# One core, attention then a dense layer then experts: SP's attention program also loads the first x block and the first dense weights, and the first splits are finer

## The chip, the cores and the metric

The kernel runs on one core of one Trainium2 chip. The metric is the device time of one launch in microseconds (us), the median of several runs. Engines are named TensorE (PE), VectorE (DVE), ScalarE (ACT), GpSimd (POOL) and SyncE (SP), as in the profile. SP only issues DMAs here and waits.

## The reference

Three stages in a row. First a delta-rule attention over 4 batches, 8 heads, 768 steps and head size 48: a state of 48x48 per head is read with q and updated with k, v and beta at each step. Its output, 3072 tokens of 384 numbers, is x of a dense layer with squared ReLU, and that layer's output goes through a routed layer of 8 experts.

```
for t in range(S):
    y[:, :, t] = einsum('bhd,bhde->bhe', q[:, :, t], state)
    state = state + bt * einsum('bhd,bhe->bhde', kt, vt - einsum('bhde,bhd->bhe', state, kt))
h = x @ w_in                       # 3072x384 @ 384x2048
x = (relu(h) ** 2) @ w_out         # 2048x384
# then skip_score = x @ w_skip, expert e = argmax(x @ w_gate), out = x + gate * relu(x @ w1[e]) @ w2[e]
```

## The kernel before

`program` calls three functions one after the other: `attention`, `dense` and `experts`. Each opens its own SBUF buffers, PSUM banks, semaphores and one block with a program for each of the five engines. At the end of a block all engines meet at a barrier, and the next function's programs start behind it. Buffers of one function lie where those of the function before lay.

**Attention.** NS = 12 steps, numbered s, each of two chunks (g = 0, 1) of 128 tokens of all 8 heads; the engines' programs run over t and do the stages of steps t - 2 to t + 2 side by side. The last stage of a step is its output. TensorE's `out_state` (reads qT, loaded anew for each step by SP's `load_qT`) and `out` fill a PSUM bank, ScalarE's `o_copy(s, g)` copies it to the buffer yT (L332), and SP's `store(s)` writes yT to the DRAM tensor xT (x_tiles in the rows) in four DMAs of 48 partitions, 96 KB each (L158). yT has no second buffer: `o_copy` of step s first waits until every store of step s - 1 has landed (semaphore xT_stored). SP's loop over t from 0 to 12 calls `load_k`, `load_q`, `load_v`, `load_qT(t)` and then `store(t - 1)`; in the last turns only load_qT (t = 11) and the stores are left. Then SP waits for all stores, and this is the end of its attention program:

```
            for t in range(NS + 1):
                ...
                if t >= 1:
                    load_qT(t)
                store(t - 1)
            sp.wait_ge(xT_stored, 16 * 2 * G * NS)
```

**Dense.** The 24 tiles of 128 tokens are taken in 6 blocks (tb) of 4. All matmuls are float32 products of a high and a low part (`product`: three matmuls of 128x512). So x and the weights are split first: ScalarE copies the high part (`split_x` L859 makes xh, `split_w` L851 and L853 make wi_h and wo_h), VectorE subtracts it from the raw tile (L921 xl, L915 wi_l, L916 wo_l). x of a block is one DMA of 768 KB to xraw (L781), split in KD = 3 pieces k; the weights are NF1 = 16 chunks f, each one DMA of 192 KB from w_in (L827, wi_raw) and one from w_out (L828, wo_raw), in RW = 4 raw buffers; chunk f from 4 on is loaded when chunk f - 4 is split (wl_done). The splits of the weights stay in SBUF for all blocks. In block 0 ScalarE and VectorE split x, then chunks 0 and 1, and then one more chunk ahead of each f. TensorE's `mm1(tb, f)` multiplies x by chunk f (nine matmuls, three for each k), ScalarE takes the ReLU (L871), VectorE squares (L931), both split again, and `mm2` multiplies by wo. At the start of block 0 mm1(0, 0) waits for all three pieces of xl and both parts of chunk 0:

```
                if f == 0:
                    pe.wait_ge(xl_done, tb * KD + KD)
                if first(tb):
                    pe.wait_ge(wl_done, 2 * f + 2)
```

SP's dense program loads w_sg (13.5 KB, L819, gate and skip weights), x of block 0, chunks 0 to 3, then two pieces of the experts' weights (er, L788, 512 KB each), then chunks 4 to 15, each behind its wait. er pieces are passed through ScalarE and VectorE, which split them, and stored again for the third stage (L793, L794).

Of the kernel before, what the change touches and what calls it, by code (L numbers as in the profile page):

```python
# [22 lines left out]
def attention(nc, kh, vh, qt, bt, c32, c16, cf, ch, xT, s_const):  # L23
# [6 lines left out]
    with ExitStack() as ctx:  # L30
# [33 lines left out]
        yT = sb("yT", [128, G, PAIRS, C])  # L64
# [16 lines left out]
        o_ready, o_out, xT_stored = (sem(n) for n in ("o_ready", "o_out", "xT_stored"))  # L81
# [38 lines left out]
        def _(sp):  # L120
# [49 lines left out]
            for t in range(NS + 1):  # L170
                load_k(t + 3)
                load_q(t + 2)
                load_v(t + 2)
                if t >= 1:
                    load_qT(t)
                store(t - 1)
            sp.wait_ge(xT_stored, 16 * 2 * G * NS)
# [532 lines left out]
def dense(nc, xT, w_in, w_out, w_sg, w1, w2, parts1, parts2, cf, x2, out, logits, s_const):  # L710
# [8 lines left out]
    with ExitStack() as ctx:  # L719
# [7 lines left out]
        RW = 4  # L727
        wi_raw = sb("wi_raw", [128, RW, KD, 128])
        wo_raw = sb("wo_raw", [128, RW, DM])
        wi_h, wi_l = sb("wi_h", [128, NF1, KD, 128], f32r), sb("wi_l", [128, NF1, KD, 128], f32r)  # L730
        wo_h, wo_l = sb("wo_h", [128, NF1, DM], f32r), sb("wo_l", [128, NF1, DM], f32r)
        sg = sb("sg", [128, KD, C + 1 + NE])
        xraw = sb("xraw", [128, BT, KD, 128])
# [7 lines left out]

        wi_loaded, wo_loaded = [sem(f"wi_loaded{i}") for i in range(RW)], [sem(f"wo_loaded{i}") for i in range(RW)]
        sg_loaded, x_loaded = sem("sg_loaded"), sem("x_loaded")
# [31 lines left out]
        def _(sp):  # L775
            def load_x(tb):
                if not first(tb):
                    sp.wait_ge(xl_done, tb * KD)
                    sp.wait_ge(xh_done, tb * KD)
                src = xT[tb * BT:tb * BT + BT] if isinstance(tb, int) else xT[bass.ds(tb * BT, BT)]  # L780
                sp.dma_start(xraw[:], src.rearrange("b (k p) t -> p b k t", p=128)).then_inc(x_loaded, 16)  # L781
# [37 lines left out]
            sp.dma_start(sg[:, :, C:], w_sg.rearrange("(k p) e -> p k e", p=128)).then_inc(sg_loaded, 16)  # L819
            load_x(0)  # L820
            for f in range(NF1):
                if f == RW:
                    load_e(0, 0, 0)
                    load_e(1, 0, 0)
                if f >= RW:
                    sp.wait_ge(wl_done, 2 * (f - RW) + 2)
                sp.dma_start(wi_raw[:, f % RW], w_in[:, 128 * f:128 * f + 128].rearrange("(k p) n -> p k n", p=128)).then_inc(wi_loaded[f % RW], 16)  # L827
                sp.dma_start(wo_raw[:, f % RW], w_out[128 * f:128 * f + 128, :]).then_inc(wo_loaded[f % RW], 16)  # L828
                if f >= NE and f % 2 == 0:
                    pass_e(0, f // 2 - NE // 2, 0, 0, (0, 0))  # L830
            with sp.Fori(1, KD) as tb:
# [16 lines left out]
        def _(act):  # L848
# [6 lines left out]
            def split_x(tb):  # L855
                act.wait_ge(x_loaded, tb * 16 + 16)
                act.wait_ge(h_ready, tb * NF1)
                for k in range(KD):
                    nc.scalar.activation(xh[:, :, k, :], xraw[:, :, k, :], ACT.Copy).then_inc(xh_done, 1)  # L859
# [26 lines left out]
            def body(tb):  # L886
# [3 lines left out]
                for f in range(AHEAD if first(tb) else 0):  # L890
# [21 lines left out]
        def _(dve):  # L912
# [32 lines left out]
            def body(tb):  # L945
# [3 lines left out]
                for f in range(AHEAD if first(tb) else 0):  # L949
# [24 lines left out]
        def _(pe):  # L974
# [498 lines left out]
def program(nc, kh, vh, qt, bt, w_in, w_out, w_sg, w1, w2, c32, c16, cr, out):  # L1473
# [6 lines left out]
    with ExitStack() as ctx:  # L1480
# [4 lines left out]
        attention(nc, kh, vh, qt, bt, c32, c16, cf, ch, xT, s_const)  # L1485
# [23 lines left out]
```

## Time and profile before

| | us |
|---|---|
| median of 3 runs (lowest, highest) | 1066.61 (1065.84, 1068.45) |
| time of the profiled execution | 1067.05 |
| its span, first to last instruction | 1065.2 |
| TensorE busy | 963.7 (90%), mean granted clock 0.961 |
| VectorE, ScalarE, GpSimd busy | 597.3, 490.3, 287.3 |
| DMA | 178.69 MB, mean 168 GB/s |

All times of the trace are counted from the start of the span. The profiled execution is one run: its time lies 0.44 us above the median, and 1.85 us of it lie outside the span. Attention takes the first 360 us or so, dense the time to about 800, experts the rest. A start and a duration of a DMA row of SP are those of its issue; the bytes arrive later, and a separate view gives the time from issue to landing. "PE clk" or the granted clock is 1.00 at 2.4 GHz and 0.50 at 1.2 GHz.

### The profile page before, as it was taken

The page shows a single profiled execution, that of the slowest core. Times are in us where ns is not written, and L with a number is a line of the kernel's source. Part 1 is how long each engine was busy: PE and PEld are TensorE (multiplying, and loading weights), DVE is VectorE, ACT ScalarE, POOL GpSimd, SP SyncE. Part 2 cuts the span into 40 slices and gives each one's busy share as a digit, 9 for nine tenths or more (in the row PEclk, how much of TensorE's full clock was granted, in tenths as well). Part 3 has the DMA queues.
Part 4 walks back from the last instruction along what each step waited for, and adds up shares of the span by engine and source line. Part 5 has one row for each costly group of instructions (what it writes and reads, how often), then busy time and mean ns, then how long its engine had stood idle before and what let it go on. Part 6 is the DMA issues. An engine that isn't in the chain of part 4 may idle for free. (4 is left out here: it accounts for less than half of the span.)

```text
span 1065.2 us, 23793 instructions
## 1 busy us (share of the span) xinstructions
PE 963.7 (90%) x8819; PEld 817.3 (77%) x8820; DVE 597.3 (56%) x1121; ACT 490.3 (46%) x874; POOL 287.3 (27%) x263
## 2 busy tenths in 40 slices
PE   5789999999999499999999999999981399999996
PEld 3578888888888378888888888888860288888986
DVE  6577777777775376544545445445436144444543
ACT  3466666666667355434434434443330133333332
POOL 5656666666653000000000000000001122332322
PEclk9799999999999799999999999999995699999999
DMA  6222333333211588466675665655549977771260
GB/s 145 46 46 76 77 77 76 76 77 77 62 33 32 149 277 302 169 244 218 207 237 177 222 222 192 235 198 206 209 183 349 382 264 281 264 260 50 63 237 13
DMA packets 97271, 178.69 MB, mean 168 GB/s; under 512 B 7866, under 2 KB 66546, under 8 KB 97200
## 3 DMA queue, kind: packets, MB, share of 16 engines
q1 hardware_dynamic: 93968, 170.33, 48.4%
q0 software_dynamic: 2944, 6.75, 1.9%
q8 instruction: 52, 0.85, 0.3%
q10 hardware_dynamic: 288, 0.61, 0.2%
q14 instruction: 19, 0.16, 0.0%
HBM read 111.14 MB, written 68.92 MB: 169 GB/s over the span
## 5 line engine op out<-in xcount | busy, mean ns | idle before, releaser
L931 DVE TENSOR_TENSOR g<-r 128x512 f32<-128x512 f32 x96 | 66.5, 693 | 187.8 <-ACT r L871 187.3
L871 ACT ACTIVATE r<-bank_d 128x512 f32<-128x512 f32 x96 | 57.4, 598 | 221.7 <-PE bank_d L980 221.7
L978 PE MATMUL bank_d<-xh,wi_l 128*128 128x512 f32 x288 | 116.2, 403 | 13.3 <-DVE wo_l L916 13.3
L1331 POOL MEMSET xg<- 128x393 f32 x1 | 0.4, 427 | 467.8 <-POOLq L719 467.8
L978 PE MATMUL bank_d<-gh,wo_l 128*128 128x512 f32 x288 | 114.6, 398 | 0.0
L979 PE MATMUL bank_d<-xl,wi_h 128*128 128x512 f32 x288 | 114.4, 397 | 0.0
L980 PE MATMUL bank_d<-xh,wi_h 128*128 128x512 f32 x288 | 114.2, 397 | 0.0
L980 PE MATMUL bank_d<-gh,wo_h 128*128 128x512 f32 x288 | 113.7, 395 | 0.0
L979 PE MATMUL bank_d<-gl,wo_h 128*128 128x512 f32 x288 | 113.6, 394 | 0.0
L298 ACT ACTIVATE P<-bank_a 128x512 f16<-128x512 f32 x120 | 66.9, 600 | 86.5 <-PE bank_a L575 86.5
L428 DVE TENSOR_TENSOR yh<-bank_a,ch 128x512 f16<-128x512 f32 x144 | 92.5, 683 | 20.9 <-PE bank_a L557 20.9
L407 DVE TENSOR_TENSOR aq<-bank_a,cf 128x512 f32<-128x512 f32 x96 | 61.7, 685 | 42.0 <-PE bank_a L528 40.9
L229 POOL TENSOR_TENSOR ah<-aq,cf 128x1024 f16<-128x1024 f32 x24 | 56.6, 2360 | 94.5 <-DVE aq L407 94.5
L305 ACT ACTIVATE PT<-bank_a 128x512 f16<-128x512 f32 x144 | 79.2, 615 | 5.8 <-PE bank_a L581 5.5
L978 PEld LDWEIGHTS bank_d<-xh,wi_l 128*128 128x128 f32 x288 | 54.7, 190 | 25.5 <-issue 13.5
L978 PEld LDWEIGHTS bank_d<-gh,wo_l 128*128 128x128 f32 x288 | 54.1, 188 | 15.2 <-DVE gl L935 2.5
L935 DVE TENSOR_TENSOR gl<-g,gh 128x512 fp32r<-128x512 f32 x96 | 65.8, 685 | 0.0
L1398 PE MATMUL bank_e<-w1h,xgTl 128*128 x132 | 54.8, 415 | 11.6 <-SPq L1150 10.5
L980 PEld LDWEIGHTS bank_d<-xh,wi_h 128*128 128x128 f32 x288 | 54.6, 190 | 12.8
L980 PEld LDWEIGHTS bank_d<-gh,wo_h 128*128 128x128 f32 x288 | 54.2, 188 | 12.9
L979 PEld LDWEIGHTS bank_d<-xl,wi_h 128*128 128x128 f32 x288 | 54.6, 190 | 12.0
L979 PEld LDWEIGHTS bank_d<-gl,wo_h 128*128 128x128 f32 x288 | 54.2, 188 | 12.2
(184 smaller groups left out, 2182.4 us busy)
## 6 DMA issues: line engine op xcount, KB each, us to landing
er<-w SPq DMA_DIRECT2D x48, 512.0 KB, 5.1
w_high<-eh SPq DMA_DIRECT2D x48, 512.0 KB, 2.7
w_low<-el SPq DMA_DIRECT2D x48, 512.0 KB, 3.9
w1h<-w_high SPq DMA_DIRECT2D x8, 1536.0 KB, 6.8
w1l<-w_low SPq DMA_DIRECT2D x8, 1536.0 KB, 10.5
w2h<-w_high SPq DMA_DIRECT2D x8, 1536.0 KB, 14.7
w2l<-w_low SPq DMA_DIRECT2D x8, 1536.0 KB, 18.8
x_rows<-row SPq DMA_DIRECT2D x24, 196.5 KB, 3.3
```

The lines of the kernel that those rows point to most:

```text
L229: nc.gpsimd.tensor_tensor(heads(ah[:, s % 2], g), heads(aq[:, 0], g), wide(ident, H), ALU.add).then_inc(ah_done, 1)
L298: nc.scalar.activation(even(heads(P[:, s % 2], g), l), packed(g, l), ACT.Copy).then_inc(p_out, 1)
L305: nc.scalar.activation(odd(heads(PT[:, s % 2], g), l), packed(4 + g, l), ACT.Copy).then_inc(pt_out, 1)
L407: nc.vector.tensor_tensor(aq[:, 0:2 + w:1 + w, h0:h0 + 3:2, :].rearrange("p k a t -> p a k t"), bank[:, gram_bank(s, part, hh), :].rearran ...
L428: nc.vector.tensor_tensor(even(heads(yh[:, l - 1], g), l), packed(g, l), even(ch[:, l + 1, :].unsqueeze(1), l).broadcast_to([128, H, C // ...
L871: nc.scalar.activation(r[:, f % 2], bank[:, f % 4, :], ACT.Relu).then_inc(r_done, 1)
L931: nc.vector.tensor_tensor(g[:, f % 2], r[:, f % 2], r[:, f % 2], ALU.mult).then_inc(g_done, 1)
L935: nc.vector.tensor_tensor(gl[:, f % 4], g[:, f % 2], gh[:, f % 4].bitcast(f32), ALU.subtract).then_inc(gl_done, 1)
L978: mm(dst, al, bh, start=first, stop=False)
L979: mm(dst, ah, bl, start=False, stop=False)
L980: return mm(dst, ah, bh, start=False, stop=last)
L1398: mm(dst, al, bh, start=first, stop=False)
```

## The change

A class `Handover` opens yT, wi_raw, wo_raw, sg, xraw and the semaphores of their loads and of xT's stores for attention and dense together, and has the functions that issue the loads. SP's attention program, in its turn t = 11, behind load_qT(11), issues w_sg, chunks 0 to 3 (eight DMAs) and x of block 0 (behind a wait for the stores of steps 0 to 3, which wrote those four tiles), and then goes on with store(10) and store(11). The wait for all stores is gone from its end and stands in the dense program behind the loads of chunks 4 to 15. In block 0, ScalarE and VectorE split piece k = 0 of x, then chunk 0, then pieces 1 and 2; TensorE's first mm1 waits for wi_l of chunk 0 alone and for one piece of xl ahead of each k.

```diff
+RW = 4
+class Handover:
+    def __init__(self, nc, ctx, w_in, w_out, w_sg, xT):
+        def sb(name, shape):
+            return ctx.enter_context(nc.sbuf_tensor(name, shape, mybir.dt.float32))
+        def sem(name):
+            return ctx.enter_context(nc.semaphore(name))
+        self.w_in, self.w_out, self.w_sg, self.xT = w_in, w_out, w_sg, xT
+        self.yT = sb("yT", [128, G, PAIRS, C])
+        self.wi_raw, self.wo_raw = sb("wi_raw", [128, RW, KD, 128]), sb("wo_raw", [128, RW, DM])
+        self.sg, self.xraw = sb("sg", [128, KD, C + 1 + NE]), sb("xraw", [128, BT, KD, 128])
+        self.wi_loaded, self.wo_loaded = [sem(f"wi_loaded{i}") for i in range(RW)], [sem(f"wo_loaded{i}") for i in range(RW)]
+        self.sg_loaded, self.x_loaded, self.xT_stored = sem("sg_loaded"), sem("x_loaded"), sem("xT_stored")
+    def load_sg(self, sp):
+        sp.dma_start(self.sg[:, :, C:], self.w_sg.rearrange("(k p) e -> p k e", p=128)).then_inc(self.sg_loaded, 16)
+    def load_w(self, sp, f):
+        sp.dma_start(self.wi_raw[:, f % RW], self.w_in[:, 128 * f:128 * f + 128].rearrange("(k p) n -> p k n", p=128)).then_inc(self.wi_loaded[f % RW], 16)
+        sp.dma_start(self.wo_raw[:, f % RW], self.w_out[128 * f:128 * f + 128, :]).then_inc(self.wo_loaded[f % RW], 16)
+    def load_x(self, sp, tb):
+        src = self.xT[tb * BT:tb * BT + BT] if isinstance(tb, int) else self.xT[bass.ds(tb * BT, BT)]
+        sp.dma_start(self.xraw[:], src.rearrange("b (k p) t -> p b k t", p=128)).then_inc(self.x_loaded, 16)
...
-        yT = sb("yT", [128, G, PAIRS, C])
+        yT, xT_stored = early.yT, early.xT_stored
...
@@ -173,8 +205,13 @@
                 load_v(t + 2)
                 if t >= 1:
                     load_qT(t)
+                if t == NS - 1:
+                    early.load_sg(sp)
+                    for f in range(RW):
+                        early.load_w(sp, f)
+                    sp.wait_ge(xT_stored, 16 * 2 * G * 4)
+                    early.load_x(sp, 0)
                 store(t - 1)
-            sp.wait_ge(xT_stored, 16 * 2 * G * NS)
...
@@ -774,11 +806,9 @@
         @block.sync
         def _(sp):
             def load_x(tb):
-                if not first(tb):
-                    sp.wait_ge(xl_done, tb * KD)
-                    sp.wait_ge(xh_done, tb * KD)
-                src = xT[tb * BT:tb * BT + BT] if isinstance(tb, int) else xT[bass.ds(tb * BT, BT)]
-                sp.dma_start(xraw[:], src.rearrange("b (k p) t -> p b k t", p=128)).then_inc(x_loaded, 16)
+                sp.wait_ge(xl_done, tb * KD)
+                sp.wait_ge(xh_done, tb * KD)
+                early.load_x(sp, tb)
...
@@ -816,18 +846,15 @@
             for n in range(2):
                 for j in range(BT):
                     sp.sem_inc(rows_out[n][j], 16)
-            sp.dma_start(sg[:, :, C:], w_sg.rearrange("(k p) e -> p k e", p=128)).then_inc(sg_loaded, 16)
-            load_x(0)
-            for f in range(NF1):
+            for f in range(RW, NF1):
                 if f == RW:
                     load_e(0, 0, 0)
                     load_e(1, 0, 0)
-                if f >= RW:
-                    sp.wait_ge(wl_done, 2 * (f - RW) + 2)
-                sp.dma_start(wi_raw[:, f % RW], w_in[:, 128 * f:128 * f + 128].rearrange("(k p) n -> p k n", p=128)).then_inc(wi_loaded[f % RW], 16)
-                sp.dma_start(wo_raw[:, f % RW], w_out[128 * f:128 * f + 128, :]).then_inc(wo_loaded[f % RW], 16)
+                sp.wait_ge(wl_done, 2 * (f - RW) + 2)
+                early.load_w(sp, f)
                 if f >= NE and f % 2 == 0:
                     pass_e(0, f // 2 - NE // 2, 0, 0, (0, 0))
+            sp.wait_ge(early.xT_stored, 16 * 2 * G * NS)
...
@@ -854,8 +881,11 @@
 
             def split_x(tb):
                 act.wait_ge(x_loaded, tb * 16 + 16)
-                act.wait_ge(h_ready, tb * NF1)
+                if not first(tb):
+                    act.wait_ge(h_ready, tb * NF1)
                 for k in range(KD):
+                    if k == 1 and first(tb):
+                        split_w(0)
                     nc.scalar.activation(xh[:, :, k, :], xraw[:, :, k, :], ACT.Copy).then_inc(xh_done, 1)
...
-                for f in range(AHEAD if first(tb) else 0):
+                for f in range(1, AHEAD if first(tb) else 0):
...
@@ -917,6 +947,8 @@
 
             def split_x(tb):
                 for k in range(KD):
+                    if k == 1 and first(tb):
+                        split_w(0)
                     dve.wait_ge(xh_done, tb * KD + k + 1)
                     nc.vector.tensor_tensor(xl[:, :, k, :], xraw[:, :, k, :], xh[:, :, k, :].bitcast(f32), ALU.subtract).then_inc(xl_done, 1)
...
@@ -980,13 +1012,15 @@
                 return mm(dst, ah, bh, start=False, stop=last)
 
             def mm1(tb, f):
-                if f == 0:
+                if f == 0 and not first(tb):
                     pe.wait_ge(xl_done, tb * KD + KD)
                 if first(tb):
-                    pe.wait_ge(wl_done, 2 * f + 2)
+                    pe.wait_ge(wl_done, 2 * f + (1 if f == 0 else 2))
                 if f >= 4 or not first(tb):
                     pe.wait_ge(r_done, tb * NF1 + f - 3)
                 for k in range(KD):
+                    if f == 0 and first(tb):
+                        pe.wait_ge(xl_done, k + 1)
...
@@ -1482,8 +1516,10 @@
         ch = ctx.enter_context(nc.sbuf_tensor("ch", [128, LEVELS + 2, 128], f16))
         logits = ctx.enter_context(nc.sbuf_tensor("logits", [128, NTILE, 1 + NE], f32))
         s_const = ctx.enter_context(nc.semaphore("s_const"))
-        attention(nc, kh, vh, qt, bt, c32, c16, cf, ch, xT, s_const)
-        dense(nc, xT, w_in, w_out, w_sg, w1, w2, parts1, parts2, cf, x2, out, logits, s_const)
+        with ExitStack() as both:
+            early = Handover(nc, both, w_in, w_out, w_sg, xT)
+            attention(nc, kh, vh, qt, bt, c32, c16, cf, ch, xT, s_const, early)
+            dense(nc, w1, w2, parts1, parts2, cf, x2, out, logits, s_const, early)
         experts(nc, x2, parts1, parts2, cf, cr, logits, out, s_const)
```

On **SP** the end of the attention program and the start of the dense one read so before (x_tiles is xT; a row with a branch is the end of a program or the jump to the next; L30 is the end of attention's):

```order
L158 DMA x_tiles<-yT 48x4x128 [waits o_out]
L158 DMA x_tiles<-yT 48x4x128
L30 UNCONDITIONAL_BRANCH [waits xT_stored]
L774 UNCONDITIONAL_BRANCH [waits barrier_Pool_Activation_PE_DVE_SP_release]
L819 DMA sg<-w_sg 128x3x9
L781 DMA xraw<-x_tiles 128x12x128
L827 DMA wi_raw<-w_in 128x3x128
L828 DMA wo_raw<-w_out 128x384
```

And so in the changed kernel, from the second load of qT of turn 11 on:

```order
L181 DMA qT<-queries 48x1024
L44 DMA sg<-w_sg 128x3x9
L47 DMA wi_raw<-w_in 128x3x128
L48 DMA wo_raw<-w_out 128x384
L47 DMA wi_raw<-w_in 128x3x128
L48 DMA wo_raw<-w_out 128x384
L47 DMA wi_raw<-w_in 128x3x128
L48 DMA wo_raw<-w_out 128x384
L47 DMA wi_raw<-w_in 128x3x128
L48 DMA wo_raw<-w_out 128x384
L52 DMA xraw<-x_tiles 128x12x128 [waits xT_stored]
L190 DMA x_tiles<-yT 48x4x128 [waits o_out]
```

The ten loads now stand between load_qT(11) and the first DMA of store(10), x last. At the end of attention's program the branch waits for nothing, and er is what dense begins with:

```order
L190 DMA x_tiles<-yT 48x4x128 [waits o_out]
L190 DMA x_tiles<-yT 48x4x128
L62 UNCONDITIONAL_BRANCH
L806 UNCONDITIONAL_BRANCH [waits barrier_Pool_Activation_PE_DVE_SP_release]
L818 DMA er<-w 128x1024 x2
L47 DMA wi_raw<-w_in 128x3x128 [waits wl_done]
```

The first wait of SP's dense program is now that of chunk 4 for wl_done. On **ScalarE** the dense program begins, before:

```order
L847 UNCONDITIONAL_BRANCH [waits barrier_Pool_Activation_PE_DVE_SP_release]
L859 ACTIVATE xh<-xraw 128x4x128 [waits h_ready,x_loaded]
L859 ACTIVATE xh<-xraw 128x4x128 x2
L851 ACTIVATE wi_h<-wi_raw 128x384 [waits wi_loaded0]
L853 ACTIVATE wo_h<-wo_raw 128x384 [waits wo_loaded0]
L851 ACTIVATE wi_h<-wi_raw 128x384 [waits wi_loaded1]
```

and in the changed kernel:

```order
L874 UNCONDITIONAL_BRANCH [waits barrier_Pool_Activation_PE_DVE_SP_release]
L889 ACTIVATE xh<-xraw 128x4x128 [waits x_loaded]
L878 ACTIVATE wi_h<-wi_raw 128x384 [waits wi_loaded0]
L880 ACTIVATE wo_h<-wo_raw 128x384 [waits wo_loaded0]
L889 ACTIVATE xh<-xraw 128x4x128 x2
L878 ACTIVATE wi_h<-wi_raw 128x384 [waits wi_loaded1]
```

Two of the three pieces of xh went behind chunk 0; VectorE's subtractions moved in the same way.

## Rows read from the trace of the kernel before

**Rows 1.** Page, part 1: engine, busy us (share of span), instructions.

```profile
PE 963.7 (90%) x8819; PEld 817.3 (77%) x8820; DVE 597.3 (56%) x1121; ACT 490.3 (46%) x874; POOL 287.3 (27%) x263
```

**Rows 2.** Groups of TensorE, 372 to 792 us: busy, mean ns, idle before.

```profile
L978 PE MATMUL bank_d<-xh,wi_l 128*128 128x512 f32 x288 | 116.2, 403 | 13.3 <-DVE wo_l L916 13.3
L978 PE MATMUL bank_d<-gh,wo_l 128*128 128x512 f32 x288 | 114.6, 398 | 0.0
```

**Rows 3.** Timeline of TensorE, 355 to 400 us: start, duration, instruction.

```profile
356.42 1.95 PE L650 MATMUL bank_a<-aq,x 128*48 128x128 f32 x32
371.63 0.77 PE L978 MATMUL bank_d<-xh,wi_l 128*128 128x512 f32 x1 [13.25 <-DVE wo_l L916]
...
375.18 0.48 PE L980 MATMUL bank_d<-xh,wi_h 128*128 128x512 f32 x1
```

**Rows 4.** Timeline of ScalarE, 355 to 400 us.

```profile
357.55 0.60 ACT L332 ACTIVATE yT<-bank_a 128x512 f32<-128x512 f32 x1 [5.07 <-PE bank_a L650]
358.43 0.60 ACT L332 ACTIVATE yT<-bank_a 128x512 f32<-128x512 f32 x1 [0.28 <-PE bank_a L650]
367.93 1.67 ACT L859 ACTIVATE xh<-xraw 128x512 fp32r<-128x512 f32 x3 [8.91 <-DMA xraw<-x_tiles]
369.50 0.51 ACT L851 ACTIVATE wi_h<-wi_raw 128x384 fp32r<-128x384 f32 x1
369.92 0.51 ACT L853 ACTIVATE wo_h<-wo_raw 128x384 fp32r<-128x384 f32 x1
...
379.77 0.51 ACT L851 ACTIVATE wi_h<-wi_raw 128x384 fp32r<-128x384 f32 x1
```

**Rows 5.** Timeline of SP (DMA issues), 280 to 400 us.

```profile
347.53 0.80 SPq L149 DMA_DIRECT2D qT<-queries  x2
...
358.17 1.82 SPq L158 DMA_DIRECT2D x_tiles<-yT  x4
...
362.97 0.48 SPq L781 DMA_DIRECT2D xraw<-x_tiles  x1
363.51 0.74 SPq L827 DMA_DIRECT2D wi_raw<-w_in  x1
...
367.90 0.91 SPq L788 DMA_DIRECT2D er<-w  x2
```

**Rows 6.** SP's waits, 340 to 395 us: total, times, longest.

```profile
SPq L30 <- DMA x_tiles<-yT: 1.6, 1, 1.6
```

**Rows 7.** Timeline of VectorE, 355 to 400 us.

```profile
362.17 0.43 DVE L970 COPY sg<-cf 128x384 f32<-128x384 f32 x1 [7.20 <-PEq L30]
370.46 0.56 DVE L915 TENSOR_TENSOR wi_l<-wi_raw,wi_h 128x384 fp32r<-128x384 f32 x1
370.93 0.55 DVE L916 TENSOR_TENSOR wo_l<-wo_raw,wo_h 128x384 fp32r<-128x384 f32 x1
```

**Rows 8.** DMAs: size, us from issue to landing; last stores, last weight.

```profile
x_tiles<-yT SPq DMA_DIRECT2D x4, 96.0 KB, 2.1
wo_raw<-w_out SPq DMA_DIRECT2D x1, 192.0 KB, 5.3
```

**Rows 9.** Stretches: busy by engine, granted clock, DMA share, GB/s.

```profile
350.00:352.00 2.00, 1.04 (x20) 0.75 (x20) 0.63 (x2) 1.43 (x4) 0.00 (x0) 1.00 0.81 193
364.00:366.00 2.00, 0.00 (x0) 0.00 (x0) 0.00 (x0) 0.00 (x0) 0.00 (x0) 0.50 0.79 224
366.00:368.00 2.00, 0.00 (x0) 0.00 (x0) 0.00 (x0) 0.07 (x1) 0.00 (x0) 0.50 1.17 315
368.00:370.00 2.00, 0.00 (x0) 0.00 (x0) 1.41 (x3) 2.00 (x5) 0.00 (x0) 0.50 1.11 330
...
372.00:374.00 2.00, 2.00 (x6) 1.52 (x6) 1.36 (x3) 0.07 (x1) 0.00 (x0) 0.50 1.03 407
```

**Rows 10.** The half microsecond in which the granted clock falls.

```profile
361.50:362.00 0.50, 0.00 (x0) 0.00 (x0) 0.00 (x0) 0.00 (x0) 0.00 (x0) 0.72 0.00 0
```

**Rows 11.** Timeline of SP behind the border from dense to experts.

```profile
802.88 5.21 SPq L1136 DMA_DIRECT2D w2l<-w_low  x1
```

More of the change, by code:

```diff
@@ L20, with attention @@
 RES = 4096.0
-def attention(nc, kh, vh, qt, bt, c32, c16, cf, ch, xT, s_const):
+RW = 4
[19 more added lines that the diff above has]
+        sp.dma_start(self.xraw[:], src.rearrange("b (k p) t -> p b k t", p=128)).then_inc(self.x_loaded, 16)
+def attention(nc, kh, vh, qt, bt, c32, c16, cf, ch, xT, s_const, early):
     f32, f16 = mybir.dt.float32, mybir.dt.float16
@@ L80, in attention @@
         x1_ready, x1_out, st_ready, stn_out, st_out = (sem(n) for n in ("x1_ready", "x1_out", "st_ready", "stn_out", "st_out"))
-        o_ready, o_out, xT_stored = (sem(n) for n in ("o_ready", "o_out", "xT_stored"))
+        o_ready, o_out = sem("o_ready"), sem("o_out")
         MG, LOW, WARM = G * MERGES, MERGES // 2, 30
@@ L707, with dense @@
 XW = DM + 1 + NE
-def dense(nc, xT, w_in, w_out, w_sg, w1, w2, parts1, parts2, cf, x2, out, logits, s_const):
+def dense(nc, w1, w2, parts1, parts2, cf, x2, out, logits, s_const, early):
     f32, f32r = mybir.dt.float32, mybir.dt.float32r
@@ L726, in dense @@
         bank = ctx.enter_context(nc.psum_tensor("bank_d", [128, 8, 512], f32))
[L727 to L729 removed]
+        wi_raw, wo_raw, sg, xraw = early.wi_raw, early.wo_raw, early.sg, early.xraw
         wi_h, wi_l = sb("wi_h", [128, NF1, KD, 128], f32r), sb("wi_l", [128, NF1, KD, 128], f32r)
         wo_h, wo_l = sb("wo_h", [128, NF1, DM], f32r), sb("wo_l", [128, NF1, DM], f32r)
[L732 to L733 removed]
         xh, xl = sb("xh", [128, BT, KD, 128], f32r), sb("xl", [128, BT, KD, 128], f32r)
@@ L740, in dense @@
         eh, el = sb("eh", [128, 2, EW], f32r), sb("el", [128, 2, EW], f32r)
-        wi_loaded, wo_loaded = [sem(f"wi_loaded{i}") for i in range(RW)], [sem(f"wo_loaded{i}") for i in range(RW)]
-        sg_loaded, x_loaded = sem("sg_loaded"), sem("x_loaded")
+        wi_loaded, wo_loaded, sg_loaded, x_loaded = early.wi_loaded, early.wo_loaded, early.sg_loaded, early.x_loaded
         wh_done, wl_done, xh_done, xl_done = sem("wh_done"), sem("wl_done"), sem("xh_done"), sem("xl_done")
@@ L948, in body @@
                     out_T(tb)
-                for f in range(AHEAD if first(tb) else 0):
+                for f in range(1, AHEAD if first(tb) else 0):
                     split_w(f)
```

## The prediction

> **What bounds the kernel now.** I started from the page, to see which engine carries the span [rows 1]. TensorE is busy for 963.7 of 1065.2 us, so time can come back only where TensorE stands still. The groups of instructions of the dense stage say where that is: in the whole stretch from 372 to 792 us the six matmul groups have one idle time in front of them, 13.3 us, put down to the split of wo_l, and none after [rows 2]. So behind its first product the dense stage runs at TensorE's pace, and whatever comes earlier at that product comes earlier at the end, unless something else has to be waited for at a fixed time. Nothing in the dense stage has one: SP's loads and stores wait for semaphores that count work.
>
> Then I read the border between attention and dense on each engine in order of time, as one chain. TensorE's last attention matmuls end at 356.42 + 1.95 = 358.37 us; its first dense matmul starts at 371.63 [rows 3]. ScalarE copies the last two yT tiles until 359.03 [rows 4]. SP issues the last four stores until 358.17 + 1.82 = 359.99 [rows 5], then stands for 1.6 us at the end of its program until they have landed [rows 6], at 361.6 (2.1 us from issue to landing [rows 8]). VectorE's first dense instruction follows at 362.17 [rows 7], 0.57 us later: that is the price of the barrier. Only now does SP issue the load of x, at 362.97 [rows 5]; it is what ScalarE waits for, which starts the first split at 367.93 [rows 4]. Three xh splits, then wi_h and wo_h, and VectorE's three xl splits before wi_l and wo_l: the last, at 370.93 + 0.55 = 371.48, releases TensorE [rows 7]. From ScalarE's start T to TensorE's start P are 3.70 us.
>
> **The change, term by term.**
>
> *The load of x and of weights 0 to 3 leaves the dense stage.* Ten DMAs (w_sg, eight weight pieces, x) go to SP's queue in attention step 11, between load_qT(11) and store(10). In the dense stage nothing of them is left, so ScalarE can start about when VectorE does now, at the barrier plus 0.57 us.
>
> *The end wait leaves the attention program.* SP arrives at the barrier when it has issued its last store. Alone this is worth 1.6 us, if that issue stays where it is. The wait comes back after the weight loads of block 0, ahead of load_x(1), tens of us after those stores: nothing is behind it but a load that already waits for block 0's xl.
>
> *What is behind the ten DMAs on SP.* load_qT(11) stays ahead of them: issued 347.53 to 348.33 [rows 5], used by TensorE only in its last 4 us of attention, so it is untouched. store(10) comes behind them. The issues, by what the same DMAs cost SP now [rows 5]: x 0.54 us with its gap (362.97 to 363.51), the eight weight pieces 4.39 (363.51 to 367.90), w_sg about as x. So store(10) is issued from 353.8 to 355.6 (four stores 1.82) instead of right behind qT. Who waits for it: the copy of yT of step 11, which overwrites what store(10) reads, and starts at 357.55 now [rows 4]. By the issues alone it would be just in time (355.6 + 2.1 us to landing = 357.7).
>
> *The queue decides.* The stores land behind 2304 KB (2.36 MB) of weights and x. Rows of the same loads, queued up, show 315 and 330 GB/s; the narrow ones of 48 partitions (stores, the end of qT) 193 [rows 9]. I have the weights' bytes flow from 350.2 us, 1.4 us after issue, as x's do now (issue 362.97; 224 GB/s in 364 to 366, as much as 0.45 MB [rows 9]). 2.36 MB at 320 GB/s are 7.4 us: 357.6. The stores' 0.39 MB then take 1.2 us (at 315) to 2.0 us (at 193), and now land about 0.4 us behind their last byte: 359.2 to 360.0. I take 359.6. ScalarE's copy starts at 359.7 instead of 357.55, ends at 360.3; SP issues the four last stores from 360.3 to 362.1 (1.82 us, back to back, as the second copy is done by 360.9). Barrier: 0.57 us. T = 362.7 instead of 367.93: **5.2 us** earlier. So the late store eats the 1.6 us of the removed wait, and some more: SP comes to the barrier at 362.1, where the landing is at 361.6 now.
>
> The Trainium skill ("DMA: Bandwidth & Descriptors", Queues, rings and completion order) says that a DMA engine takes the descriptors of a ring in order, which speaks against putting big loads ahead of a store that is waited for; the trace agrees so far as x, issued first, lands first (367.9 [rows 4]; the last weight, issued at 367.4, at 372.7 [rows 8]). By that page's HBM limit of 358 GB/s per core the estimate would be bytes through at 357.9, landed at 358.3, and T at 361.4.
>
> *The finer split.* ScalarE now does xh(0), wi_h(0), wo_h(0), then the other two xh. By the pitches of 0.52 (xh to xh, 0.53) and 0.42 us [rows 4], wo_h(0) starts at T + 0.94 and VectorE's wi_l at T + 1.48 (now 0.96 us behind the start of wi_h). It takes 0.56, and TensorE starts 0.15 us later: P = T + 2.2 instead of T + 3.7: **1.5 us**. What is late next? xl(1), behind wo_l on VectorE, ends at about T + 3.1, P + 0.9; TensorE needs it after three cold products, P + 1.3 (the ninth product starts 3.55 us behind the first, 0.44 us apart [rows 3]). xl(2) ends at P + 1.5, needed at P + 2.6. Weight chunk 1 is split by P + 2.5, needed at P + 3.9. None is late.
>
> *Clock.* TensorE's granted clock was 1.00 (2.4 GHz) and fell to 0.50 (1.2 GHz) within 361.5 to 362.0, TensorE having done nothing since 358.37 [rows 10]; the first nine dense products ran at that level's pace. By my T TensorE stands still 6.5 us, in the best case 4.4: both longer than those 3.4 us, so it starts cold either way and I put nothing down.
>
> *Behind P.* The loads of er now go first and alone, weight 4 is issued at P + 0.5 (now, behind wo_l of chunk 0, P − 0.1) with a shorter queue in front of it, and ScalarE splits it at 379.77, P + 8.1 [rows 4]: cover of over 2 us at the 5.3 us that a weight takes to land in a full queue [rows 8]. At zero. SBUF buffers are added and moved, no instruction of another stage changes: zero.
>
> **Sum:** 5.2 + 1.5 = 6.7 us, P = 364.9. The profiled execution took 1067.05 us, 0.44 above the median of 1066.61; taken off the median: **1059.9 us**. A measurement of this kernel can tell about 0.3% (3.2 us) from no change. Ends of the unknown term: stores not late, T = 359.99 + 0.57 = 360.56, total 8.8 us, 1057.8; stores landed 1.6 us later than I take, 5.1 us, 1061.5.
>
> **The rivals.**
> 1. *The stores are not late.* The DMA engines moved 407 GB/s in 372 to 374 us [rows 9]. At that rate the weights and x are through at 356.0, the stores are bound by their issue, and T is 360.6: 8.8 us, 1057.8. Against it: from 366 to 370, with the same transfers, they moved 315 and 330.
> 2. *The burst runs at the narrow rate.* At 193 GB/s 2.75 MB take 14.2 us: landed at 364.8, 5.2 us later than my 359.6, leaves 1.5 us: 1065.1. Speaks for it: that is what the queue moves at 350 to 352 now [rows 9], just where the burst would be. Against it: that stretch has stores only, paced by their issue (96 KB in 0.45 us).
> 3. *ScalarE or TensorE is not ready at the barrier.* Both have idled for 8.9 and 13.3 us there, which would hide a late first instruction; only VectorE and SP are seen to start at once [rows 5, 7]. If they had to fetch something, the price is that of a small transfer, 2.1 us as a store's, to that of one in a queue, 5.3 [rows 8]: 1062.0 to 1065.2. Against it: VectorE does the same jump and starts 0.57 us behind the last landing. The Trainium skill ("Runtime: NRT & Kernel Launch", Instruction fetch mechanics) states that a branch to a page outside the two held makes the engine fetch it first; the engines do branch here.
> 4. *SP is held at issuing.* Later in this kernel, behind three loads of 1536 KB, one issue took 5.21 us [rows 11], 4.76 more than the 0.45 of a store. If three of the burst's issues were held like that ahead of store(10), the stores would go out by 369.9 and land at 372.0, 12.4 us later than my 359.6: 5.7 us slower than before, 1072.3. It decides from a hold of 8.6 us on, two such issues. Against it: 4.7 MB were issued ahead of that hold within 1.5 us; here some 1.2 MB are outstanding at most (2.36 issued by 353.7, 1.1 moved), and now, with 2 MB outstanding at 368.8, two er loads are issued in 0.91 us [rows 5].
>
> **How the numbers follow.** My forecast 0.63, rival 1 0.18, rival 2 0.08, rival 3 0.07, rival 4 0.04. Faster by over 0.3%: 0.63 + 0.18 + 0.05 (the near part of rival 3) + 0.03 (rival 2 at a rate in between) = 0.89. Slower: rival 4, 0.04. Within 0.3%: the rest, 0.07. The range runs from 1057.0 (rival 1, less 0.8 us, as single runs lie 0.8 under the median) to 1063.3 (the late end 1061.5 and as much as single runs lie above the median, 1.8).
>
> **What would show it.** P near 364.9 (my case) or 362.8 (rival 1). The ten DMAs at 348.4 to 353.8 us, SP's issues under 0.8 us each (else rival 4). The first yT copy of step 11 at 359.7, released by a DMA and no longer by TensorE; at 357.6 it is rival 1, at over 363 rival 2. ScalarE's xh(0) within 0.1 us of VectorE's sg copy; if later by over 1 us, rival 3. TensorE 2.2 us behind xh(0), with no idle time over 0.1 us in its first 30 products, eight of them at 0.43 us. All wrong, if attention before 347 us takes another time, if TensorE has idle time in dense block 0, or if the 6.7 us seen at P are not there at the end.

## The result, and the profile after

| | before | changed |
|---|---|---|
| median (lowest, highest), us | 1067.53 (1065.84, 1068.76), 4 runs | 1053.78 (1050.30, 1054.95), 4 runs |
| ratio, 95% interval | | 0.9875 [0.9858, 0.9893] |
| time and span of the profiled execution | 1067.05, 1065.2 | 1054.95, 1053.1 |

The change is worth 13.3 us by the ratio (11.4 to 15.2 by its interval). The forecast was 6.7 us, and the result lies below the range of 1057.0 to 1063.3: the direction was right, the size was not. The forecast expected everything at the border from attention to dense, so that is read first. The page's engines, TensorE's groups from 366 to 800 us, and its timeline (start, duration, line, operation, idle time before and its releaser) in the changed kernel:

```profile
PE 954.0 (91%) x8819; PEld 816.8 (78%) x8820; DVE 597.0 (57%) x1121; ACT 490.2 (47%) x874; POOL 287.3 (27%) x263
```

```profile
L1010 PE MATMUL bank_d<-xh,wi_l 128*128 128x512 f32 x288 | 114.8, 399 | 8.3 <-DVE wi_l L945 8.3
L1010 PE MATMUL bank_d<-gh,wo_l 128*128 128x512 f32 x288 | 112.9, 392 | 0.0
```

```profile
357.31 1.95 PE L687 MATMUL bank_a<-aq,x 128*48 128x128 f32 x32
367.53 0.77 PE L1010 MATMUL bank_d<-xh,wi_l 128*128 128x512 f32 x1 [8.26 <-DVE wi_l L945]
...
777.46 0.40 PE L1012 MATMUL bank_d<-gh,wo_h 128*128 128x512 f32 x1
```

Two things are to be seen. TensorE's gap at the border fell from 13.25 [rows 3] to 8.26 us: 5.0 us, not 6.7. And TensorE is busy for 9.7 us less (963.7 [rows 1] to 954.0), with the same 8819 matmuls. In the second group the mean of one fell from 398 [rows 2] to 392 ns; one group's 1.7 us looks small, but there are six such groups. The last dense matmul of the kernel before started here:

```profile
790.60 0.39 PE L980 MATMUL bank_d<-gh,wo_h 128*128 128x512 f32 x1
```

From the first dense matmul to the last were 790.60 − 371.63 = 418.97 us and are 777.46 − 367.53 = 409.93: 9.04 us less, by a stage of which no instruction was changed. The spans balance so: 5.0 at the border, 9.0 in dense, less 0.9 because attention ended later in this execution (359.26 instead of 358.37) and 1.0 because the experts took longer (274.6 before, 275.6 now, last dense start to the end of the span): 12.1 us = 1065.2 − 1053.1.

The other engines at the border, ScalarE, VectorE and SP, in the changed kernel:

```profile
362.51 1.09 ACT L369 ACTIVATE yT<-bank_a 128x512 f32<-128x512 f32 x2 [9.15 <-DMA x_tiles<-yT]
365.38 0.63 ACT L889 ACTIVATE xh<-xraw 128x512 fp32r<-128x512 f32 x1 [1.78 <-PEq L62]
365.92 0.51 ACT L878 ACTIVATE wi_h<-wi_raw 128x384 fp32r<-128x384 f32 x1
```

```profile
365.49 0.43 DVE L1002 COPY sg<-cf 128x384 f32<-128x384 f32 x1 [9.64 <-PEq L62]
366.87 0.56 DVE L945 TENSOR_TENSOR wi_l<-wi_raw,wi_h 128x384 fp32r<-128x384 f32 x1
```

```profile
349.26 0.43 SPq L44 DMA_DIRECT2D sg<-w_sg  x1
349.73 0.49 SPq L47 DMA_DIRECT2D wi_raw<-w_in  x1
...
353.81 0.43 SPq L52 DMA_DIRECT2D xraw<-x_tiles  x1
...
365.84 0.84 SPq L818 DMA_DIRECT2D er<-w  x2
```

One issue stands out in SP's queue. The four stores of store(10), which follow the ten loads, begin here (the same timeline from 354.3 to 357.5 us, and from 358.7 to 359):

```profile
354.28 3.28 SPq L190 DMA_DIRECT2D x_tiles<-yT  x1
358.60 0.46 SPq L190 DMA_DIRECT2D x_tiles<-yT  x1
```

SP was held for 3.28 us at the first of them; in the kernel before, the issue of such a store takes 0.32 to 0.47 us. The fourth, the last row, therefore went out at 358.60, less than a microsecond before TensorE's end.

The chain that sets TensorE's start is the one that was forecast. The copy of yT is released by a DMA, the last landing of store(10) (358.60 + 3.8 us, the landing below). ScalarE's xh(0) starts within 0.11 us of VectorE's first copy. wi_l releases TensorE, 2.15 us behind xh(0). But the copy starts 3.25 us behind TensorE's last attention matmul (362.51 − 359.26), where 1.33 was forecast (359.7 − 358.37). Stretches of the burst (us; busy and count of TensorE, its weight loads, VectorE, ScalarE, GpSimd; granted clock; DMA share; GB/s), and two landings, of x and of the last store of store(10) (KB, us from issue):

```profile
351.00:352.00 1.00, 0.53 (x10) 0.30 (x9) 0.56 (x1) 0.70 (x2) 0.00 (x0) 1.00 0.97 107
353.00:354.00 1.00, 1.00 (x34) 0.92 (x32) 0.38 (x1) 0.36 (x1) 0.00 (x0) 1.00 1.11 326
...
359.00:360.00 1.00, 0.27 (x6) 0.01 (x2) 0.00 (x0) 0.00 (x0) 0.00 (x0) 1.00 1.20 306
360.00:361.00 1.00, 0.00 (x0) 0.00 (x0) 0.00 (x0) 0.00 (x0) 0.00 (x0) 1.00 0.68 195
361.00:362.00 1.00, 0.00 (x0) 0.00 (x0) 0.00 (x0) 0.00 (x0) 0.00 (x0) 1.00 0.07 21
362.10:362.50 0.40, 0.00 (x0) 0.00 (x0) 0.00 (x0) 0.00 (x0) 0.00 (x0) 1.00 0.00 0
```

```profile
x_tiles<-yT SPq DMA_DIRECT2D x1, 96.0 KB, 3.8
xraw<-x_tiles SPq DMA_DIRECT2D x1, 768.0 KB, 7.6
```

The middle of the burst ran at 326 GB/s, as forecast, its tail at 306 and 195. In one early microsecond the DMA engines were busy at 107 GB/s; w_sg's pieces of 36 bytes are in it, beside the end of qT. From 361 to 362 us still 21 GB/s moved at a DMA share of 0.07, which is about one of the 16 DMA engines at work alone (1/16 is 0.06): one engine was a microsecond behind the others with its part of the last store. The bytes end at about 362.1 and the copy starts at 362.51: the 0.4 us from last byte to landing held. The first of the four stores, held at its issue, landed 6.1 us after that began.

### The profile page after: what moved, and what is told of

Read it like the earlier page. It is cut to its first block and busy times, and to the rows that moved or that the text cites. A ratio compares the mean times of both kernels' runs of the same rounds, so it can differ in the third digit from the quotient of the medians.

```text
span 1053.1 us, 23791 instructions
## 1 busy us (share of the span) xinstructions
PE 954.0 (91%) x8819; PEld 816.8 (78%) x8820; DVE 597.0 (57%) x1121; ACT 490.2 (47%) x874; POOL 287.3 (27%) x263
## 5 line engine op out<-in xcount | busy, mean ns | idle before, releaser
L957 DVE TENSOR_TENSOR el<-er,eh 128x1024 fp32r<-128x1024 f32 x48 | 58.8, 1226 | 8.4 <-ACT eh L895 8.4
```

## Where the 9 us in dense come from: six placements

**The theories.** The starts of the 1728 dense matmuls are 232 ns apart in the median before and 227 ns after; 5.2 ns for each of 1728 make the 9.0 us. The change moved buffers: sg and xraw are now opened ahead of the split weights, and yT (4096 bytes) ahead of all. The start bytes of the buffers in a partition, and those bytes modulo 256:

```
                      before            changed
wi_h (held)           34400   96        46304  224
wo_l (held)          108128   96       120032  224
xh   (streamed)      140512  224       144608  224
gh   (streamed)      160992  224       165088  224
```

Every matmul reads a held operand (a split weight, loaded first) and a streamed one. Theory R: they are quick when both start at the same byte modulo 256. Theory O: the weights' own place matters. Theory S: the program matters (loads, waits or splits leave TensorE something). In the expectations below S is called rival T, O theory W, and theory P stands for O and R together: placement of whatever kind.

**e1_place_only** is the kernel before with the changed placement and nothing else. (Attention's buffers move with it, behind yT; in e2 and e11 they stay.)

```diff
-        wi_raw = sb("wi_raw", [128, RW, KD, 128])
-        wo_raw = sb("wo_raw", [128, RW, DM])
+        wi_raw, wo_raw, sg, xraw = (HELD[n] for n in ("wi_raw", "wo_raw", "sg", "xraw"))
...
+            for n, shape in (("yT", [128, G, PAIRS, C]), ("wi_raw", [128, 4, KD, 128]), ("wo_raw", [128, 4, DM]),
+                             ("sg", [128, KD, C + 1 + NE]), ("xraw", [128, BT, KD, 128])):
+                HELD[n] = both.enter_context(nc.sbuf_tensor(n, shape, f32))
```

> The kernel before with yT, wi_raw, wo_raw, sg and xraw opened for attention and dense together, so every buffer lies where the changed kernel has it, and no instruction, wait or order changed. Theory P (placement): the 2% shorter pitch of the dense matmuls (median 232 ns before, 227 ns after) comes from where the buffers lie: pitch 227 ns, time some 8 to 9 us under before, about 1059. Rival T (the new start of the dense stage, its splits or its DMA order, sets the pitch): pitch stays 232 ns and the time stays at 1067.

Measured: median 1057.93 us (4 runs) against 1066.8, ratio 0.9927 [0.9908, 0.9946]. Its gap is that of before, its products are those of after:

```profile
L976 PE MATMUL bank_d<-xh,wi_l 128*128 128x512 f32 x288 | 115.1, 400 | 13.4 <-DVE wo_l L914 13.4
L976 PE MATMUL bank_d<-gh,wo_l 128*128 128x512 f32 x288 | 112.9, 392 | 0.0
```

So placement alone gives most of the gain, and its products have the spacing of 227 ns: theory S falls.

**e2_place_weights** moves two lines of the kernel before: the weights by 7808 bytes, the streamed tiles by none.

```diff
         wo_raw = sb("wo_raw", [128, RW, DM])
-        wi_h, wi_l = sb("wi_h", [128, NF1, KD, 128], f32r), sb("wi_l", [128, NF1, KD, 128], f32r)
-        wo_h, wo_l = sb("wo_h", [128, NF1, DM], f32r), sb("wo_l", [128, NF1, DM], f32r)
         sg = sb("sg", [128, KD, C + 1 + NE])
         xraw = sb("xraw", [128, BT, KD, 128])
+        wi_h, wi_l = sb("wi_h", [128, NF1, KD, 128], f32r), sb("wi_l", [128, NF1, KD, 128], f32r)
+        wo_h, wo_l = sb("wo_h", [128, NF1, DM], f32r), sb("wo_l", [128, NF1, DM], f32r)
```

> The kernel before with sg and xraw opened ahead of the split weights in dense: the four split weight buffers lie 7808 bytes higher, everything TensorE streams (xh, xl, gh, gl) where it was. If the pitch depends on where the weights lie, or on how they lie to the streamed tiles modulo some hundred bytes: pitch 227 ns, about 1059 us. If it depends on where the streamed tiles lie: 232 ns, 1067 us. Rival T: 232 ns, 1067 us.

Measured: 1056.46 us (4 runs), ratio 0.9915 [0.9895, 0.9934], spacing 227 ns. The streamed tiles need not move for it.

**e3_place_all** shifts all dense buffers of the kernel before by 4096 bytes together: `pad = sb("pad", [128, 1024])` ahead of wi_raw.

> The kernel before with a pad of 4096 bytes ahead of all of dense's buffers: weights and streamed tiles all 4096 bytes higher. If what counts is an offset below 4096 bytes: pitch stays 232 ns, 1067 us. If what counts is where the streamed tiles lie in large pieces (they now lie exactly where the changed kernel has them): 227 ns, about 1059 us. Rival T: 232 ns, 1067 us.

Measured: 1066.84 us (10 runs), ratio 1.0006 [0.9993, 1.002], spacing 232 ns: nothing.

**e4_after_old_place** is the changed kernel with the weights and streamed tiles back at their old bytes modulo 4096.

```diff
         wi_raw, wo_raw, sg, xraw = early.wi_raw, early.wo_raw, early.sg, early.xraw
+        pad1 = sb("pad1", [128, 96])
         wi_h, wi_l = sb("wi_h", [128, NF1, KD, 128], f32r), sb("wi_l", [128, NF1, KD, 128], f32r)
         wo_h, wo_l = sb("wo_h", [128, NF1, DM], f32r), sb("wo_l", [128, NF1, DM], f32r)
+        pad2 = sb("pad2", [128, 928])
```

> The changed kernel with pads of 384 and 3712 bytes, so that the split weights and the streamed tiles lie as before modulo 4096 bytes, all its program kept. Theory P with offsets below 4096 bytes: pitch back at 232 ns, and what is left of the gain is that of the program alone: border 5 us shorter, time about 1062. Rival T: pitch 227 ns, time 1054.

Measured: 1062.06 us (1057.56 to 1063.78, 11 runs), ratio 0.9962 [0.995, 0.9974], spacing 232 ns. This is what the program itself brings: 4.1 us (2.8 to 5.3 by the interval). Its gap at the border is 7.63 us. The same group in e3 and e4, as before:

```profile
L979 PE MATMUL bank_d<-gh,wo_l 128*128 128x512 f32 x288 | 114.4, 397 | 0.0
```

```profile
L1012 PE MATMUL bank_d<-gh,wo_l 128*128 128x512 f32 x288 | 114.5, 397 | 0.0
```

These four still allow theory O, since all quick kernels had the weights at 224. Two more part it from R, both the kernel before with a pad of 128 bytes: **e10_all_128** has `pad = sb("pad", [128, 32])` ahead of all dense buffers (weights 224, streamed 96), **e11_streamed_128** has it behind wo_l (weights 96, streamed 96).

> The kernel before with a pad of 128 bytes ahead of all of dense's buffers. Split weights then start at 224 bytes modulo 256 (as in the fast placements), streamed tiles at 96. Theory W (the weights' own offset modulo 256 counts): pitch 227 ns, about 1058. Theory R (weights and streamed tiles must lie alike modulo 256): 232 ns, 1067.

> The kernel before with a pad of 128 bytes behind the split weights: weights stay at 96 bytes modulo 256, streamed tiles go from 224 to 96. Theory W: 232 ns, 1067. Theory R: 227 ns, about 1058.

Measured: e10 1066.94 us (10 runs), ratio 1.0001 [0.9987, 1.0016]; e11 1058.73 (4 runs), 0.9925 [0.9904, 0.9947]. The group in e10, and in e11:

```profile
L979 PE MATMUL bank_d<-gh,wo_l 128*128 128x512 f32 x288 | 114.5, 398 | 0.0
```

```profile
L979 PE MATMUL bank_d<-gh,wo_l 128*128 128x512 f32 x288 | 113.0, 392 | 0.0
```

| held, streamed (mod 256) | kernels | spacing | ratio |
|---|---|---|---|
| 96, 224 | before, e3, e4 | 232 ns | e3 1.0006 |
| 224, 96 | e10 | 232 ns | 1.0001 |
| 224, 224 | after, e1, e2 | 227 ns | e1 0.9927, e2 0.9915 |
| 96, 96 | e11 | 227 ns | 0.9925 |

Theory O falls on e10 and e11, R stands: alike modulo 256 is quick, 128 apart is slow, wherever the two lie. A pad also moves the other tiles behind it, which ScalarE and VectorE use; but over the some 410 spacings of each trace in which ScalarE, VectorE and GpSimd did nothing, the medians are the same as over all: 231 ns before, 232 in e10, 227 in e11 and 227 in the changed kernel. So it is not these engines' work beside TensorE. In the dense stage only these two distances were tried (e12 below tries 96 bytes in the experts), so whether the chip's own step is 256, or what others cost, is open, and so is the mechanism. The Trainium skill ("TensorE: Matmul & The Clock Gate", Step-by-step: what each phase is for) says that weights and streamed operand have an SBUF read port each, so that the next weights' load takes nothing from the running matmul; the rows show 2% that hangs on where the two lie to each other. Whether it is the load of the weights that costs this, no run here shows.

## The border, part by part

These are the changed kernel with one part undone or moved. A single execution's end is uncertain by how fast attention ran in it, so they are read by the gap, from the end of TensorE's last attention matmul to its first dense one (8.26 us in the changed kernel), with the medians behind. How far a gap scatters by itself: before and in e1, e2, e3, e10 and e11, which have the same program at the border, it is 13.25 to 13.72 us; in e4, which has that of the changed kernel, it is 7.63 us against 8.26. Differences under some 0.6 us are not to be read.

**e7_coarse_split** takes the finer split back: ScalarE and VectorE split all of x before chunk 0, and mm1(0, 0) waits for all of it.

```diff
                 for k in range(KD):
-                    if k == 1 and first(tb):
-                        split_w(0)
...
-                for f in range(1, AHEAD if first(tb) else 0):
+                for f in range(AHEAD if first(tb) else 0):
...
-                    pe.wait_ge(wl_done, 2 * f + (1 if f == 0 else 2))
+                    pe.wait_ge(wl_done, 2 * f + 2)
```

> The changed kernel without its finer first splits: all of x first, then chunk 0, and TensorE waits for all of it. By the prediction's term TensorE starts 3.7 instead of 2.2 us behind ScalarE's first split: 1.5 us slower, about 1055.3. If something else released TensorE: no difference.

```profile
364.47 1.67 ACT L887 ACTIVATE xh<-xraw 128x512 fp32r<-128x512 f32 x3 [1.78 <-PEq L62]
```

```profile
368.17 0.77 PE L1006 MATMUL bank_d<-xh,wi_l 128*128 128x512 f32 x1 [9.87 <-DVE wo_l L944]
```

From xh(0) to TensorE it takes 3.70 us, 2.15 in the changed kernel: the finer split is worth 1.55 us, the gap says 1.6. The medians (1054.42 and 1053.78) are 0.6 apart, less than the scatter of a few us among single runs; the profile alone carries the size, and the stretch from xh(0) to TensorE above all, as the scatter of the stores' landing is not in it.

**e8_wait_back** puts `sp.wait_ge(xT_stored, 16 * 2 * G * NS)` back at the end of SP's attention program, and takes it out of the dense one.

> The changed kernel with the wait for the last stores back at the end of SP's attention program. The stores take 2.1 us to land; SP stood 1.6 us there before the change: barrier 1.6 us later, about 1055.4. If the barrier's time hides it: no difference.

```profile
SPq L62 <- DMA x_tiles<-yT: 1.6, 1, 1.6
```

```profile
368.35 0.76 PE L1010 MATMUL bank_d<-xh,wi_l 128*128 128x512 f32 x1 [9.81 <-DVE wi_l L945]
```

SP waits 1.6 us again and the gap grows by 1.55. The median is 1055.13, 1.35 up.

**e6_sg_late** moves `early.load_sg(sp)` from ahead of the weights to the start of SP's dense program, to price the 36-byte pieces.

> The changed kernel with w_sg (13.5 KB in pieces of 36 bytes) loaded first in the dense stage, as before, instead of first in the burst. If its small pieces hold the DMA engines (107 GB/s at a full share in 351 to 352 us of the changed kernel's profile): store(10) lands 0.7 to 1.2 us earlier, the border is that much shorter, about 1053 us. If they do not: no difference, 1053.8.

```profile
366.22 0.77 PE L1010 MATMUL bank_d<-xh,wi_l 128*128 128x512 f32 x1 [7.91 <-DVE wi_l L945]
```

The gap is 0.35 us shorter, less than the scatter above: the price of w_sg's pieces is not told from nothing, and the 0.7 to 1.2 us expected are not there. Median 1053.52, ratio 0.9873 [0.9857, 0.9889]: not to be told from the changed kernel.

**e5_store_first** issues the ten loads behind store(10) instead of ahead of it.

```diff
                     load_qT(t)
+                store(t - 1)
                 if t == NS - 1:
...
                     early.load_x(sp, 0)
-                store(t - 1)
```

> The changed kernel with the ten loads issued behind store(10) instead of ahead of it. If the late store(10) is what holds the border (the first yT copy of step 11 starts at 362.5 there, 3.2 us after TensorE is done): the copy is released by TensorE again, T then waits for x's landing, at about 362.2 instead of 365.4 in the changed kernel's profile, so 3 us less at the border, about 1050.7 us. Rival (the barrier or the load of x would be late anyway): within 1 us of 1053.8.

```profile
355.32 0.60 ACT L369 ACTIVATE yT<-bank_a 128x512 f32<-128x512 f32 x1 [5.08 <-PE bank_a L687]
...
360.76 0.63 ACT L889 ACTIVATE xh<-xraw 128x512 fp32r<-128x512 f32 x1 [3.97 <-DMA xraw<-x_tiles]
```

```profile
362.91 0.77 PE L1010 MATMUL bank_d<-xh,wi_l 128*128 128x512 f32 x1 [6.76 <-DVE wi_l L945]
```

The yT copy is released by TensorE again, and VectorE's first copy starts 2.55 us behind TensorE's end (358.70 − 356.15) instead of 6.23. But x, the last of the ten loads, now also stands behind the stores, and SP was held for 1.79 us at the load ahead of it; ScalarE waits for x until 360.76. The gap is 6.76; 1050.83 us, ratio 0.9852 [0.9835, 0.9869].

**e9_x_first** is e5 with x first, then the weights, w_sg last.

```diff
                     sp.wait_ge(xT_stored, 16 * 2 * G * 4)
                     early.load_x(sp, 0)
+                    for f in range(RW):
+                        early.load_w(sp, f)
+                    early.load_sg(sp)
```

> As the run with store(10) first, but x ahead of the weights and w_sg last. There VectorE's first dense instruction ran 2.06 us before ScalarE's, which waited for x, the last of 3.1 MB to land. If that wait is all that is left: ScalarE starts with VectorE, the border (TensorE's last attention matmul to its first dense one) falls from 6.8 to 4.7 us, about 1048.8 us. Rival (weights or the barrier are late next): the border stays above 6 us, 1050.8.

```profile
361.36 0.63 ACT L889 ACTIVATE xh<-xraw 128x512 fp32r<-128x512 f32 x1 [1.42 <-PEq L62]
```

```profile
357.34 1.95 PE L687 MATMUL bank_a<-aq,x 128*48 128x128 f32 x32
363.50 0.47 PE L1010 MATMUL bank_d<-xh,wi_l 128*128 128x512 f32 x1 [4.21 <-DVE wi_l L945]
363.81 0.39 PE L1011 MATMUL bank_d<-xl,wi_h 128*128 128x512 f32 x1
...
364.53 0.79 PE L1010 MATMUL bank_d<-xh,wi_l 128*128 128x512 f32 x1
365.12 0.63 PE L1011 MATMUL bank_d<-xl,wi_h 128*128 128x512 f32 x1
```

The gap is 4.21, just under the 4.4 of the prediction's best case, and ScalarE waits for nothing but the barrier. (SP was held at three of the loads here, for 0.89 to 1.28 us each; nothing waited for them.) 1049.2 us (5 runs), ratio 0.9836 [0.9817, 0.9856].

**e12_experts_96** carries theory R to the experts: e9 with `pad_e = sb("pad_e", [128, 24])` ahead of xgTh. The held tiles of tokens (xgT, hT) then start at 96 modulo 256, as the streamed expert weights do, instead of at 0.

> As the run with x first, with a pad of 96 bytes in the experts stage ahead of xgTh, so that the tiles held in TensorE (xgT, hT) start at 96 bytes modulo 256, as the streamed w1 and w2 do; before they start at 0. Theory R as found in the dense stage (held and streamed operands alike modulo 256): the 128x512 matmuls of w1 go from 231 to 237 ns down to 227 ns, some 400 of them, 2 to 4 us, about 1046.5. Rival (in this stage the offset does not set the pitch, or TensorE does not set the time): pitch unchanged, 1049.2.

TensorE's groups from 780 to 1050 us in e9, then in e12:

```profile
L1433 PE MATMUL bank_e<-w2l,hTh 128*128 x168 | 56.9, 339 | 0.0
...
L1434 PE MATMUL bank_e<-w1h,xgTh 128*128 x132 | 52.9, 401 | 0.0
L1433 PE MATMUL bank_e<-w1l,xgTh 128*128 x132 | 52.7, 400 | 0.0
```

```profile
L1434 PE MATMUL bank_e<-w2l,hTh 128*128 x168 | 56.3, 335 | 0.0
...
L1435 PE MATMUL bank_e<-w1h,xgTh 128*128 x132 | 52.3, 396 | 0.0
L1434 PE MATMUL bank_e<-w1l,xgTh 128*128 x132 | 52.1, 395 | 0.0
```

Each of these groups lost about 0.6 us. Of the three others two lost as much, and w1h with xgTl next to nothing (414 to 413 ns in the mean). From the first expert matmul to the last it is 1.9 us less (250.6 to 248.7), the low end of what was expected. Median 1047.08 us (5 runs), ratio 0.9815 [0.9796, 0.9835], which overlaps that of e9, so one execution of each carries this verdict; here too the spacings fell (medians 177 to 173 ns for w2, 232 to 227 for w1l). It is the quickest kernel here, 6.7 us under the changed one.

## Why the prediction was wrong

**The step that failed** is "SBUF buffers are added and moved, no instruction of another stage changes: zero". Moving them was worth 7.8 us alone (e1, 1 − 0.9927 of 1067), 9.3 us in the changed kernel (0.9962 in e4 to 0.9875), and 9.0 us in the trace. The program part is 4.1 us (e4) to 5.5 us (e1 to the changed kernel), below the 6.7 forecast; each of these figures is good to 1 or 2 us, by the intervals. Had the moved buffers not mattered, the time would have been e4's 1062.06, inside the range and 2.2 us above the forecast. No row ahead of the prediction shows that the pace hangs on the place. The prediction knew that buffers move, took it for enough that no instruction of another stage changes, and had no rival against that.

**The size of the first term.** The border's chain was named right and ended 1.7 us later than forecast, counted from TensorE's end. Behind TensorE's end, the yT copy came at 3.25 us, not 1.33 (1.9 late). From copy to xh(0) it took 2.87, not 3.0; from there to TensorE 2.15, not 2.2. What the sum had wrong is in two of its terms. The issues: the prediction let SP issue the four stores in 1.82 us, all of them over 2.7 us before TensorE's end (355.6 to 358.37); the first alone took 3.28 us, and the last was issued at 358.60, 0.66 us before the end at 359.26. The bytes: the stretches of 107 and 195 GB/s at the start and the end of the burst, and the last microsecond, in which one DMA engine worked alone (21 GB/s), are slower than the 320 and the 193 to 315 GB/s put down. The 0.4 us from last byte to landing held. How the held issue and the slower bytes share the 1.9 us was not told apart.

**Rival 4, in part.** Its sign, issues over 0.8 us, was looked for at the ten loads, which took 0.43 to 0.49 us each. The hold came one issue later, at the first store: 3.28 us, and 2.55 to 3.43 us at the same place in e4, e6, e7 and e8. It is well below the 8.6 us from which this rival decides, but the argument against it (1.2 MB outstanding at most, where SP had issued freely with 2 MB outstanding) did not bear: by these figures the bytes outstanding do not tell when SP is held. What does was not tested.

**The steps that held.** The finer split: 1.5 forecast, 1.55 found (e7). The removed wait: 1.6 forecast, 1.55 found (e8). ScalarE was ready within 0.11 us of VectorE and TensorE without delay, so rival 3 falls: the trace has no transfer of the instruction queue from 357 to 374 us. Rival 2's 193 GB/s was not what the burst ran at: its full stretches have 295 to 335 GB/s. They stay under the 358 GB/s that the prediction took from the Trainium skill for its second estimate, while [rows 9] show 407 in another stretch. Rival 1 needed stores that are not late; they were late, and e5 and e9 show what it would have been: gaps of 6.76 and 4.21 us. The cold start: the first spacings are 0.56 and seven of 0.43 us before, 0.56 and six of 0.43 in the changed kernel. Shortening the gap did not spare it even in e9: after three quick products, eight spacings of 0.42 to 0.59 follow, and the tenth product starts 3.75 us behind the first, in the changed kernel 3.74.

## What to carry to other kernels

When a change moves buffers, compare the start bytes of what TensorE holds and what it streams, modulo 256, in both kernels, and price a difference by the number of matmuls: 5 ns on 1728 products was more than the whole reordering of loads. Test placement by itself, with pads. Loads put ahead of a store on one queue delay it by what they take to drain, and the store's issue can be held as well (3.28 us here), so look at the duration of every issue behind a burst and not only of those in it. Put the store first, then the load that is used first, then the rest.

## What the runs showed of the hardware

- **Start bytes.** Products of 128x512 follow each other at 227 ns where held and streamed operand start alike modulo 256, at 232 ns where they start 128 apart, also while VectorE, ScalarE and GpSimd do nothing.
- **Issues.** Behind the queued loads of 2.36 MB SP was held for 3.28 us at the issue of a store of 96 KB (2.55 to 3.43 us in four more kernels with the store there); in the kernel before, such an issue took 0.32 to 0.47 us. With 2 MB outstanding before, by [rows 5] and [rows 9], no issue was held.
- **The granted clock falls at no fixed distance from the last matmul.** Before, it fell from 1.00 3.35 us after TensorE's end (358.37 to 361.72, worked out from the 0.72 in [rows 10]). In the changed kernel TensorE ended at 359.26, and the clock still stood at 1.00 in 361 to 362 above; 364.00 to 364.50 had 0.64, which puts the fall at 364.14, 4.88 us behind. In e9 TensorE ended at 359.29, started again at 363.50 with the clock at 1.00, and fell right behind its first products:

```profile
364.00:364.50 0.50, 0.00 (x0) 0.00 (x0) 0.00 (x0) 0.00 (x0) 0.00 (x0) 0.64 0.70 165
```

```profile
363.00:364.00 1.00, 0.50 (x2) 0.48 (x3) 1.00 (x3) 1.00 (x3) 0.00 (x0) 1.00 0.77 172
364.00:365.00 1.00, 0.91 (x3) 0.47 (x2) 1.00 (x3) 1.00 (x4) 0.00 (x0) 0.65 0.98 401
365.00:366.00 1.00, 1.00 (x4) 0.71 (x4) 1.00 (x4) 0.51 (x2) 0.00 (x0) 0.50 1.00 401
```

(the first row is the changed kernel, the other three are e9).

- **Attention's pace differs between executions.** From 48 to 60 us the changed kernel's profile had a clock of 0.87, that of e5 1.00, with nearly the same work, and in the next 12 us e5 did 245 matmuls, the changed kernel 198; e5's attention ended 3.1 us earlier (356.15 and 359.26). The scatter of 3 to 5 us among single runs goes with it: of the 19 runs of the kernel before beside e1, the four under 1065 us had a mean granted clock of 0.964 or 0.965, the others 0.960 to 0.962. What makes one execution quicker is open. This is why the border was read by its gap. Stretches of the changed kernel, then of e5:

```profile
48.00:60.00 12.00, 8.26 (x136) 7.11 (x137) 8.23 (x16) 7.02 (x12) 6.78 (x4) 0.87 0.01 2
60.00:72.00 12.00, 11.48 (x198) 10.47 (x198) 6.37 (x11) 7.60 (x17) 7.15 (x4) 0.84 0.39 88
```

```profile
48.00:60.00 12.00, 8.25 (x144) 7.11 (x140) 8.88 (x18) 6.71 (x12) 7.13 (x4) 1.00 0.01 2
60.00:72.00 12.00, 11.34 (x245) 9.79 (x244) 8.29 (x16) 9.26 (x20) 7.66 (x5) 1.00 0.42 99
```
